# Experts entered without a branch, with splits and loads in another order

**Profile.** The page is one execution under the profiler, slowest core; times in us unless marked ns, Lnnn a source line. Parts: engine busy times, 40 slices in busy tenths (PEclk is TensorE's granted clock), DMA queues, the critical chain, the costliest instruction groups (busy, mean ns, idle before and its releaser), DMA issues.

```text
span 477.3 us, 8988 instructions
## 1 busy us (share of the span) xinstructions
PE 437.8 (92%) x3443; PEld 406.8 (85%) x3443; DVE 335.3 (70%) x661; ACT 244.6 (51%) x484; POOL 137.4 (29%) x113
## 2 busy tenths in 40 slices
PE   3588799999999999999999999979869999999994
PEld 1357488999889999899999999968769999999993
DVE  1587769887886766876666888780776877977831
ACT  4183467766564546554466667540661643553520
POOL 1420222324314423124333374230132033023022
PEclk9699889999999999999999999997899999999997
DMA  8999673730023130200070012217375676668200
GB/s 308 421 333 390 246 236 100 251 95 2 20 75 111 36 95 1 66 29 28 25 265 0 3 50 81 85 39 249 128 245 175 219 259 224 235 210 264 77 31 30
DMA packets 31878, 68.47 MB, mean 143 GB/s; under 512 B 2756, under 2 KB 22492, under 8 KB 31440
## 3 DMA queue, kind: packets, MB, share of 16 engines
q1 hardware_dynamic: 25040, 53.55, 33.0%
q10 hardware_dynamic: 4480, 9.49, 5.1%
q0 software_dynamic: 2304, 4.74, 2.7%
HBM read 55.93 MB, written 14.19 MB: 147 GB/s over the span
## 4 chain that ended last, share of the span: by engine, by line
PE 81%; DVE 6%; DMA 6%; issue 3%; ACT 2%; POOLq 0%; SPq 0%; POOL 0%; ACTq 0%; DVEq 0%
PE acc L1444 22%; PE bank L1427 20%; PE acc L1561 6%; PE bank L1561 6%; DMA xs<-dispatched 5%; PE bank L1476 3%; PE bankA L1476 3%; PE bankA L1404 3%; PE bankA L1342 3%; PE bankA L1324 2%; PE bankA L1427 2%; PE bank L1528 1%; DVE w_lo L1071 1%; PE bankA L1326 1%; PE bank L1485 1%
## 5 line engine op out<-in xcount | busy, mean ns | idle before, releaser
L544 POOL TENSOR_SCALAR mu<-mu 128x384 f32<-128x384 f32 x64 | 79.8, 1246 | 179.5 <-ACT mu L668 179.4
L1071 DVE TENSOR_TENSOR w_lo<-stage,w_hi 128x768 fp32r<-128x768 f32 x64 | 59.4, 953 | 18.3 <-ACT w_hi L685 18.3
L966 DVE TENSOR_TENSOR g_raw<-mh,ml 128x384 f32<-128x384 f32 x64 | 35.9, 561 | 49.9 <-ACT ml L676 49.4
L1444 PE MATMUL acc<-w_out_hi,g_hi 128*128 128x392 f32 x192 | 65.4, 341 | 0.3 <-ACT lg L779 0.3
L1427 PE MATMUL bank<-xT_hi,w_in_hi 128*128 128x384 f32 x177 | 65.2, 368 | 0.3 <-DVE xT_lo L940 0.2
L565 POOL DMA_INDIRECT out<-xa,tok x24 | 30.6, 1275 | 120.6 <-DVE xa L1121 104.4
L1444 PE MATMUL acc<-w_out_hi,g_lo 128*128 128x392 f32 x192 | 65.2, 340 | 0.0
L1444 PE MATMUL acc<-w_out_lo,g_hi 128*128 128x392 f32 x192 | 65.2, 340 | 0.0
L1427 PE MATMUL bank<-xT_lo,w_in_hi 128*128 128x384 f32 x177 | 60.0, 339 | 0.0
L1427 PE MATMUL bank<-xT_hi,w_in_lo 128*128 128x384 f32 x177 | 60.0, 339 | 0.0
L678 ACT ACTIVATE g_hi<-g_raw 128x384 fp32r<-128x384 f32 x64 | 33.6, 525 | 44.9 <-DVE g_raw L966 44.9
(11 more groups left out here) (209 smaller groups left out, 1043.3 us busy)
## 6 DMA issues: line engine op xcount, KB each, us to landing
stage<-in_moe_w SPq DMA_DIRECT2D x16, 1536.0 KB, 6.5
qkk<-in_qk SPq DMA_DIRECT2D x12, 704.0 KB, 4.6
dispatched<-far SPq DMA_DIRECT2D x4, 1158.0 KB, 11.2
vt<-in_v SPq DMA_DIRECT2D x12, 384.0 KB, 4.5
xs<-dispatched SPq DMA_DIRECT2D x9, 386.0 KB, 6.8
w_in_raw<-in_moe_w_in ACTq DMA_DIRECT2D x4, 768.0 KB, 9.3
w_turned<-in_moe_w_out_turned ACTq DMA_DIRECT2D x1, 3072.0 KB, 17.4
w_out_raw<-in_moe_w_out ACTq DMA_DIRECT2D x2, 1536.0 KB, 17.3
```

Of the source, the lines that this page charges most:

```text
L544: nc.gpsimd.tensor_scalar(mu[:, n % 2], mu[:, n % 2], E20, None, ALU.min).then_inc(s_um, 1)
L966: vec.tensor_tensor(g_raw[:, (n - 1) % GR], mh[:, (n - 1) % 2], ml[:, (n - 1) % 2], ALU.mult).then_inc(s_g, 1)
L1071: vec.tensor_tensor(lo[:, part], stage[m][:, part], hi[:, part].bitcast(FP32), ALU.subtract).then_inc(s_lo, 1)
L1444: last = mm(acc_bank[j][:, 0:WO], gT[a][:, n % GR, j * P:(j + 1) * P], w[b][:, f], start=(f == 0 and a == b), stop=(f == NF1 - 1 and a == 1))
```

**Old kernel.**

- median of 3 runs: 477.89 us (475.37 to 477.94)
- the profiled execution's own time: 479.25 us
- span of the profiled execution: 477.3 us
- mean granted TensorE clock: 0.963
- busy: PE, DVE, ACT, POOL: 92%, 70%, 51%, 29%
- chain that ended last: PE, DVE, DMA, issue: 81%, 6%, 6%, 3%

**Computes.**

```python
f = 1.0 / (1.0 + np.exp(-f_logit))                    # 2 x 8 heads x 768 steps x 48
for t in range(S):
    state = f[:, :, t, :, None] * state + np.einsum('bhd,bhe->bhde', k[:, :, t], v[:, :, t])
    y[:, :, t] = np.einsum('bhd,bhde->bhe', q[:, :, t], state)
...
h = x @ w_in                                          # 1536 x 384 @ 384 x 2048
g = h * np.tanh(np.log1p(np.exp(h)))                  # (sp = h above 20)
x = g @ w_out
...
logits = x @ w_gate                                   # 384 x 8
expert_idx = np.argmax(logits, axis=1)
# gate_w: softmax weight of the chosen expert; token i takes the next free slot of its expert
h = np.maximum(np.einsum('ecd,edf->ecf', disp, w1), 0.0)   # 8 x 384 x 1024
y = np.einsum('ecf,efd->ecd', h, w2)
out[i] = gate_w[i] * y[expert_idx[i], pos[i]]         # 0 for tokens beyond the capacity
```

**Change tried.** It does five things. (1) `wide` is now one flag, found by VectorE after expert 3, and read behind all experts; `first_expert` and `expert(e)` follow the tail with no branch and always take 240 slots; with the flag set, a pass `all_slots` over all 384 slots of each expert follows, which does not run on this data. (2) The stand-in increments of semaphores for the last 128 slots, and the loads of those slots, are gone. (3) In `first_expert` ScalarE and VectorE split four pieces of w1 of expert 1 ahead of the ReLU and lo parts of expert 0's second half, and the transposes of expert 1's rows stand in the middle of expert 0's last product. (4) The w2 of expert e is split during expert e itself, piece by piece with the first product, and the rows of expert e are loaded ahead of its w2. The w2 of expert 1 is loaded earlier in the queue. (5) For gate groups 3 and 4 of 5, ScalarE's Ln writes the log gates directly, and VectorE's pass that takes the larger of it and the negative logit is left out (`SAFE` goes from 40 to 39, and the exact logs are restored where the flag is set).

```diff
+PLAIN = 3
...
-                     ("first_hidden", 0), ("first_hidden", 1), ("most",)]
+                     ("first_hidden", 0), ("first_hidden", 1)]
     out += [("split", 0, i) for i in range(5, 8)]
...
 # SyncE
             load_slots(0, 0, SB).then_inc(s_early, 16)
-            load_expert(1, 0)
+            load_expert(1, 0).then_inc(s_w[0], 16)
+            load_expert(1, 1).then_inc(s_w[1], 16)
             for i in range(TG, 2 * TG):
                 sp.wait_ge(s_sc[i], 16 * (NG // 2))
             sp.wait_ge(s_te2, 1)
             load_slots(1, 0, SB).then_inc(s_xs[1], 16)
-            load_expert(1, 1)
-            load_slots(0, 0, SB).then_inc(s_xs[0], 16)
-            for e in range(2):
-                load_slots(e, SB, SC).then_inc(s_xs3[e], 16)
+            load_slots(0, 1, SB).then_inc(s_xs[0], 16)
             for e in range(2, E):
-                load_expert(e, 0)
-                load_expert(e, 1)
-                sp.wait_ge(s_yo, (e - 1) * SC)
-                sp.wait_ge(s_te, (e - 1) * SB)
-                sp.wait_ge(s_te3, e - 1)
+                load_expert(e, 0).then_inc(s_w[0], 16)
+                sp.wait_ge(s_yo, (e - 1) * SB)
+                sp.wait_ge(s_te, (e - 2) * SB)
                 sp.wait_ge(s_tk, e - 1)
                 load_slots(e, 0, SB).then_inc(s_xs[e % 2], 16)
-                load_slots(e, SB, SC).then_inc(s_xs3[e % 2], 16)
+                load_expert(e, 1).then_inc(s_w[1], 16)
...
 # ScalarE
+                if k < PLAIN or unsafe:
+                    nc.scalar.activation(x, x, ACT.Ln, bias=1.0).then_inc(s_fn, 1)
+                else:
+                    nc.scalar.activation(nl[:, a:b, 0:DM], x.rearrange("p (t n) -> p t n", t=b - a), ACT.Ln, bias=1.0
+                                         ).then_inc(s_pl, 1)
...
             def first_expert():
+                for i in range(4):
+                    split(1, i)
                 for i in range(2):
                     h_relu(1, i)
                 for i in range(2):
-                    split(1, i)
-                for i in range(2):
                     h_hi(1, i)
-                for i in range(2, 8):
-                    split(1, i)
-                act.sem_inc(s_er, 2 * NF2)
...
+            def expert(e):
+                act.wait_ge(s_ey, e * SB)
+                for f in range(NF2):
+                    act.wait_ge(s_eh, (e - 1) * NF2 + f + 1)
+                    nc.scalar.activation(hs[0][:, f, 0:NARROW], up_bank[f % 4][:, 0:NARROW], ACT.Relu).then_inc(s_er, 1)
+                    if f % 2 == 0:
+                        split(e, 4 + f // 2)
+                if e + 1 < E:
+                    for i in range(4):
+                        split(e + 1, i)
...
 # VectorE
+                if k >= PLAIN and not unsafe:
+                    return
...
-                for i in range(2):
-                    split(1, i)
+                split(1, 0)
+                split(1, 1)
+                scale(0, 0)
+                split(1, 2)
+                split(1, 3)
                 for i in range(2):
                     h_lo(1, i)
-                dve.sem_inc(s_hl, NF2)
-                for i in range(2, 4):
-                    split(1, i)
                 rows_in(1)
                 tokens(0)
-                for c in range(SB):
-                    scale(0, c, min(P, NARROW - c * P))
-                for i in range(4, 8):
-                    split(1, i)
-                skip_last_slots(0)
+                scale(0, 1, NARROW - P)
...
 # TensorE
             def first_expert():
-                pe.sem_inc(s_te, SB)
-                pe.sem_inc(s_eh, NF2)
-                down_first(0, b5, P)
-                pe.wait_ge(s_xe, SB)
+                down_first(0, b5, P).then_inc(s_ey, 1)
+                pe.wait_ge(s_xe2, 1)
                 for i in range(2):
                     h_up([[x[:, 0, kc, P:2 * P] for kc in range(KC)] for x in xe], i, range(KC)).then_inc(s_eh1, 1)
-                rows_in(1)
                 for i in range(2):
                     pe.wait_ge(s_hl1, i + 1)
                     h_turn(1, i)
-                down_first(1, b2, NARROW - P)
-                skip_last_slots()
+                down_first(1, b2, NARROW - P, range(QUAD))
+                rows_in(1)
+                down_first(1, b2, NARROW - P, range(QUAD, NF2)).then_inc(s_ey, 1)
...
 # TensorE, ScalarE and VectorE alike; SyncE and GpSimd read the flag too
-            pe.wait_ge(s_wide, 2)
-            any_wide = pe.value_load(wide[0:1, E:E + 1], min_val=0, max_val=1)
-            with pe.If(any_wide == 0):
-                first_expert()
-                for e in range(1, E):
-                    expert(e, None)
+            pe.wait_ge(s_wide, 1)
+            any_wide = pe.value_load(wide[0:1, 0:1], min_val=0, max_val=1)
             with pe.If(any_wide != 0):
-                pe.wait_ge(s_hl1, 2)
-                is_wide = [pe.value_load(wide[0:1, e:e + 1], min_val=0, max_val=1) for e in range(E)]
+                for i in range(2):
+                    pe.wait_ge(s_out[i], 16 * (E * SB // 2))
                 for e in range(E):
-                    expert(e, is_wide)
+                    all_slots(e)
```

More of the change, by code:

```diff
@@ L52 @@
 Y_MAX = 40.0
-SAFE = 40.0
+SAFE = 39.0
 SPLITS = 8
@@ L191, in tail_schedule @@
     out += [("first_turn", 0), ("first_turn", 1), ("next_rows",)]
-    out += [("scatter", T + j) for j in range(TG)] + [("first_hidden", 0), ("first_hidden", 1), ("most",)]
+    out += [("scatter", T + j) for j in range(TG)] + [("first_hidden", 0), ("first_hidden", 1)]
     out += [("split", 0, i) for i in range(5, 8)]
-    out.append(("experts",))
+    out += [("experts",)]
     return out
@@ L391, in build @@
         s_xs = [sem(f"slots_in{i}") for i in range(2)]
-        s_xs3 = [sem(f"last_slots_in{i}") for i in range(2)]
         s_early, s_held, s_lim, s_zsh = (sem("early_slots_in"), sem("held_counted"), sem("shift_ready"),
@@ L407, in build @@
         s_out = [sem(f"out_written{i}") for i in range(2)]
+        z_w, z_x, z_te = sem("all_weights_in"), sem("all_slots_in"), sem("all_slots_transposed")
+        z_hi, z_lo, z_xh, z_xe = (sem("all_weights_hi"), sem("all_weights_lo"), sem("all_slotsT_hi"),
+                                  sem("all_slotsT_ready"))
+        z_eh, z_er, z_hl, z_ey = sem("all_h"), sem("all_h_relu"), sem("all_h_lo"), sem("all_y")
+        z_tk, z_yo = sem("all_tokens_ready"), sem("all_y_scaled")
+        z_out = [sem(f"all_out_written{i}") for i in range(2)]
         block = ctx.enter_context(nc.Block())
@@ L561, in _ @@
                         pool.wait_ge(s_tk, e + 1)
-                        for n in range(e * SC, (e + 1) * SC):
+                        for n in range(e * SB, (e + 1) * SB):
                             pool.wait_ge(s_yo, n + 1)
-                            c = n % SC
+                            c = n % SB
                             pool.indirect_dma_start(out, bass.IndirectOffsetOnAxis(tok[:, e % 2, c:c + 1], 0),
@@ L567, in _ @@
                                                     ).then_inc(s_out[n % 2], 16)
+            pool.wait_ge(s_wide, 1)
+            any_wide = pool.value_load(wide[0:1, 0:1], min_val=0, max_val=1)
+            with pool.If(any_wide != 0):
+                for n in range(E * SC):
+                    e, c = divmod(n, SC)
+                    pool.wait_ge(z_tk, e + 1)
+                    pool.wait_ge(z_yo, n + 1)
+                    pool.indirect_dma_start(out, bass.IndirectOffsetOnAxis(tok[:, e % 2, c:c + 1], 0),
+                                            yo[:, n % 2, 0:DM], None, bounds_check=N - 1, oob_is_err=False
+                                            ).then_inc(z_out[n % 2], 16)
         @block.scalar
@@ L603, in gate, with logits_again @@
                 act.wait_ge(s_fe, k + 1)
-                nc.scalar.activation(x, x, ACT.Ln, bias=1.0).then_inc(s_fn, 1)
+                if k < PLAIN or unsafe:
[3 more added lines that the diff above has]
+                                         ).then_inc(s_pl, 1)
+            def logits_again():
+                for k in range(PLAIN, len(GATES)):
+                    a, b = GATES[k]
+                    act.dma_start(fb[:, k % 2, 0:(b - a) * DM].rearrange("p (t n) -> p t n", t=b - a), f_in[:, a:b]
+                                  ).then_inc(s_again, 16)
             def pre(T):
@@ new lines, in expert, with all_slots @@
+            def expert(e):
[8 more added lines that the diff above has]
+                        split(e + 1, i)
+            def all_slots(e):
+                act.wait_ge(z_w, 32 * (e + 1))
+                if e:
+                    act.wait_ge(z_ey, e * SC)
+                for m in range(2):
+                    for c in range(4):
+                        part = slice(c * CH, (c + 1) * CH)
+                        nc.scalar.activation(wts[0][m][0][:, part], stage[m][:, part], ACT.Copy).then_inc(z_hi, 1)
+                for f in range(NF2):
```

(186 more changed lines are left out.)

190 lines of the change are left out of this document (75 added, 115 removed).

**Estimate beforehand.** TensorE was taken to set the end (busy 92% of the span, 81% of the chain of waits). Gains of 3.1 + 2.4 + 1.6 + 0.9 + 4.7 + 1.5 = 14.2 us, less 1.2 charged, from 477.9 gave 465 us, range 460 to 471.

**Outcome.** Run time went down by 3.4%.

| | before | after |
|---|---|---|
| median | 476.76 us (475.37 to 477.94, 4 runs) | 460.28 us (459.72 to 461.17, 4 runs) |
| ratio, 95% interval | | 0.9657, 0.9618 to 0.9696 |
| the profiled execution's own time | 479.25 us | 459.72 us |
| span of the profiled execution | 477.3 us | 457.8 us |
| mean granted TensorE clock in it | 0.963 | 0.987 |

What follows compares the result with a forecast made beforehand.

Steps and rivals of the forecast that it cites:

- their moving: Expert 2's rows, loaded ahead of its second weight: 4.7 us back, from TensorE's 3.7 us wait and some 1 us behind it.
- the slow matmuls behind it: Behind the wait for expert 2's rows: a pass of 4.83 us for 4.16, together with slow transposes some 1 us.
- the wait on these lo parts: Expert 0's second half: 2.4 us wait for lower parts of hidden rows; 0.8 stays with splits moved ahead, 1.6 back.
- the clock term: Expert 0's second half: its pass took 6.00 us for 4.16; the 1.8 us clock loss may come again, so 0.9 back.
- its gap: Removed branch, ahead of expert 0's first product pass: TensorE waits 3.1 us for nothing shown; 3.1 us back.
- the low clock behind it: Expert 0's first product pass, 7.06 us for 4.16 at full clock: of 2.9 us of low clock, 2.4 back.
- leaving out two VectorE passes over the log gates: In the opening: one of the two passes ends a 1.7 us wait of TensorE; 1.5 us back taken.
- What was charged against it: 1.2 us off the gain: w2 split in its own expert, later rows tenths late, mid-pass transposes, GpSimd's flag read at the end.

**Why the prediction was right, and where it was wrong.**

The forecast was 465 us with a range of 460 to 471; the median is 460.28, at the low edge. The sign and the places were right, the sum was too small: 12.9 us forecast, 16.5 measured. (1.1 us of the distance between 465 and 460.28 come from the start: 477.89 was the median of three executions of the kernel before, 476.76 is that of four.)

**The main cause is the order of the loads.** The rows of expert 2 and of the later ones stood in SyncE's order behind the same expert's second weight, which itself waited for the splits of the expert ahead. The forecast gave their moving 4.7 us, for expert 2 alone. Done alone in the kernel before it brought 6.2 us (476.43 to 470.2, ratio 0.986, interval 0.9821 to 0.9899), the largest single part of the 16.5. In the traces the stretch from expert 1's first product to the end fell from 133.0 to 127.2 us. The wait of 3.7 us for expert 2's rows and the slow matmuls behind it account for most of it. These slow matmuls cost 1.55 us (six transposes 1.54 for 0.66, the pass 4.83 for 4.16), where the forecast had 1. The small waits of two later experts, 0.7 us together, which the forecast left out, went too. In the kernel after, expert 2's rows are issued 7.6 us ahead of their use, where it was 4.1, and land in 4.9 us, where it was 7.8; by these numbers either alone would have ended most of the wait of 3.7 us. For the later experts the landing is hardly faster (a median of 6.4 us over all loads, 7.0 before).

**The order in the first expert.** In expert 0's second half two splits stood between the ReLU and the lo parts that TensorE needs. The forecast gave 1.6 us for the wait on these lo parts and 0.9 for the clock behind it, 2.5 in all. With the old order put back alone, TensorE waited 2.5 us again, where it waits 0.5 in the kernel after, the next twelve matmuls took 3.84 us for 2.34, and the stretch from the end of that half's first product to expert 1 was 3.4 us longer. Between the kernels before and after it fell by 2.8 (9.87 to 7.08). The mechanism was right; the clock term was halved as unsure, and it came in full: in all three traces with this wait (2.4, 2.4 and 2.5 us) low clock followed. The time rose by 5.3 us with the order put back; some 2 of these lie outside this stretch, and no run settles what they are.

**The branch.** The forecast gave 3.1 us for its gap and 2.4 for the low clock behind it. The second is the step that failed. The pass of 24 matmuls behind the gap took 7.06 us in the trace before; but with the branch put back alone it took 4.40, and in the kernel before with only the rows' load moved, the gap was again 3.1 us and the pass 4.43. So that low clock is no fixed price of the branch: the one profiled execution had it, with a granted clock of 0.59 in the pass, where the other two had full clock. That execution took 479.25 us where the median is 476.76, and its mean granted clock of 0.963 is under all fourteen later ones of the same kernel (0.967 to 0.983). How many of those lost clock at this place isn't known, as only the one was profiled. Put back alone, the branch opened a gap of 2.4 us and cost 2.8 us of time. Most of it isn't the flag: with the experts behind the blocks of the earlier test and no flag read ahead of them, a gap of 1.8 us and 2.3 us of time stayed. In that gap the trace has two DMA transfers of instructions, and in the kernel after none at the same place.

The Trainium skill, "Runtime: NRT & Kernel Launch", under Instruction fetch mechanics, says that a taken branch to a target outside the current pages makes the engine fetch that page by DMA before it goes on. By the Trainium skill, "Advanced Engine Details and Errata", under Control Flow Timing, a branch itself takes about 51 to 108 ns. The gap of 1.8 us at the jump over the other branch's code and the transfers in it agree with the first; the second is too small to explain it. No run here changed the length of the code.

**The opening.** The forecast gave 1.5 us for leaving out two VectorE passes over the log gates. Put back, they lengthened the stretch up to the second test by 2.1 us (mean of three kernels with them, 36.46, over that of four without, 34.31), and the time by 2.9. One pass ended a wait of 1.7 us; the other tenths are put down to the second pass, which no run took out alone.

**What was charged against it.** The forecast took off 1.2 us for w2 splits just in time, late rows, transposes in the middle of a product and a flag at the end. Hardly any of it came: from expert 1's first product to expert 7's last, 119.00 us, TensorE is busy for 119.00, and from there to the end of the span it is 7.1 us, where it was 6.9 before. The stretch from expert 1 to the end, 127.2 us with the loads' order alone changed, is 126.1 in the kernel after, so the rest of the change brought another 1.1 us there.

By the traces the parts are 5.8 + 3.4 + 2.4 + 2.1 + 1.1 = 14.8 us. By the times they are 6.2 + 5.3 + 2.8 + 2.9 = 17.2. The measured 16.5 lies between. What separates the three isn't settled: the clock of the opening is one part, as it differs between the traces (a granted clock of 0.56 near 58 us in the kernel before, 1.00 in the kernel after) and no run held it still. So the forecast was near partly by luck: one term of 2.4 us, the low clock behind the branch, was wrong, and the others, left small or charged for nothing, were short by more.

**What to carry to other kernels.**

Look in the DMA queue for a small load that the next stage needs at once and that stands behind a large one with a later wait: its time from issue to landing (7.0 against 3.4 us with the order alone changed), and what its issuing engine waits for ahead of it, both count. Hold the one against the other: the load was issued 4.1 us ahead of its use and took 7.8 before, and 7.6 ahead and took 4.9 after. A wait that shows no releaser beside a conditional block was worth about its own length here (2.4 us of gap, 2.8 of time); whether clock was lost behind it can't be read from one execution, so compare the same matmuls in a second trace. Where one part is done alone or undone, read the stretch that it touches in the trace too, since the total carries what varies elsewhere.

**What the runs showed of the hardware.**

TensorE's clock fell behind like waits in some executions and not in others. Behind a gap of 3.1 us the same 24 matmuls took 7.06 us (granted clock 0.59) in the trace of the kernel before and 4.43 us (1.00) in that with only the rows' load moved, which acts later; behind the gap of 2.4 us with the branch put back, 4.40. Near 58 us, nine matmuls took 3.18 us in the traces of the kernel before, with the branch, with the blocks and with the order put back, 3.05 with the rows moved, and 1.77 to 1.79 in that of the kernel after and with the opening put back.

The Trainium skill, "TensorE: Matmul & The Clock Gate", in its part on the clock gate, says of the start of a kernel that the number of matmuls at the low level varies from run to run. The 7.06 and 4.43 us show the like in the middle of one.

Leaving a block whose other branch holds much code held TensorE up for 1.8 us and VectorE for 1.5, while ScalarE, which leaves the same kind of block there, went from one split to the next without idling: seven in 5.23 us (5.24 in the kernel after).
